# Sums over eight keys and values: VectorE's strided reduction replaced by GpSimd's additions of halves

**Profiler page.** The page is one execution under the profiler, slowest core; times in us unless marked ns, Lnnn a source line. Parts: engine busy times, 40 slices in busy tenths (PEclk is TensorE's granted clock), DMA queues, the critical chain, the costliest instruction groups (busy, mean ns, idle before and its releaser), DMA issues.

```text
span 1590.7 us, 20670 instructions
## 1 busy us (share of the span) xinstructions
PE 1551.3 (98%) x7612; PEld 1254.0 (79%) x7612; DVE 824.2 (52%) x1198; ACT 398.9 (25%) x707; POOL 134.5 (8%) x118
## 2 busy tenths in 40 slices
PE   6979999999999999999999999999999999999999
PEld 5758777787778777787888888888888888888887
DVE  6768787877877877778742333221212212222121
ACT  3322232322323223223232222221211212212121
POOL 2862000000000000000000076000000000000000
PEclk9989999999999999999999999999999999999999
DMA  7743222131312213132120032100101001011000
GB/s 225 240 148 88 78 65 59 56 86 38 104 38 77 79 36 109 33 86 63 32 77 11 1 119 67 53 24 30 53 0 53 29 23 53 0 53 53 0 27 27
DMA packets 80259, 99.06 MB, mean 62 GB/s; under 512 B 41824, under 2 KB 41824, under 8 KB 80224
## 3 DMA queue, kind: packets, MB, share of 16 engines
q1 hardware_dynamic: 75744, 83.90, 17.7%
q0 software_dynamic: 4480, 14.68, 3.0%
HBM read 68.16 MB, written 30.41 MB: 62 GB/s over the span
## 4 chain that ended last, share of the span: by engine, by line
PE 87%; DVE 8%; issue 2%; ACT 2%; DMA 1%; SPq 0%; DVEq 0%; ACTq 0%
PE ps L400 82%; PE ps L453 2%; DVE probs_t L797 2%; PE ps L425 2%; DVE act_l L824 1%; PE ps L412 1%; DVE g L816 1%; ACT g_h L609 1%; DVE probs L760 1%; DVE row_sum L769 1%; DMA io<-x_scratch 1%; DVE row_max L757 1%; ACT probs L619 0%; DVE slots L848 0%; DVE k_sum L737 0%
## 5 line engine op out<-in xcount | busy, mean ns | idle before, releaser
L400 PE MATMUL ps<-act_h,slots 128*128 128x512 f32 x2304 | 749.1, 391 | 0.0
L400 PEld LDWEIGHTS ps<-act_h,slots 128*128 128x128 f32 x2304 | 433.6, 188 | 90.3 <-issue 0.9
L400 PE MATMUL ps<-act_l,slots 128*128 128x512 f32 x1152 | 449.0, 390 | 0.0
L400 PE MATMUL ps<-g_h,slots 128*128 128x512 f32 x1152 | 387.7, 398 | 5.5 <-DVE g_l L811 5.5
L609 ACT ACTIVATE g<-ps 128x512 f32<-128x512 f32 x224 | 133.3, 595 | 612.9 <-PE ps L400 612.9
L400 PEld LDWEIGHTS ps<-g_h,slots 128*128 128x128 f32 x1152 | 217.7, 189 | 65.7 <-issue 9.6
L400 PEld LDWEIGHTS ps<-act_l,slots 128*128 128x128 f32 x1152 | 217.0, 188 | 44.2
L811 DVE TENSOR_TENSOR g_l<-g,g_h 128x512 fp32r<-128x512 f32 x216 | 160.9, 745 | 152.1 <-ACT g_h L609 152.1
L895 DVE TENSOR_TENSOR g<-g,ps 128x512 f32<-128x512 f32 x72 | 49.4, 686 | 355.2 <-ACT g L609 355.2
L400 PE MATMUL ps<-g_l,slots 128*128 128x512 f32 x576 | 226.3, 393 | 0.0
L609 ACT ACTIVATE g_h<-g 128x512 fp32r<-128x512 f32 x216 | 136.5, 632 | 287.5 <-DVE g L816 230.3
(11 more groups left out here) (53 smaller groups left out, 772.8 us busy)
## 6 DMA issues: line engine op xcount, KB each, us to landing
raw_k<-in_k SPq DMA_DIRECT2D x32, 288.0 KB
raw_v<-in_v SPq DMA_DIRECT2D x32, 288.0 KB
raw_q<-in_q SPq DMA_DIRECT2D x64, 144.0 KB
x_scratch<-x_pair SPq DMA_DIRECT2D x32, 288.0 KB, 2.1
io<-x_scratch SPq DMA_DIRECT2D x9, 1024.0 KB, 5.5
y_scratch<-io SPq DMA_DIRECT2D x36, 256.0 KB, 2.1
io<-y_scratch SPq DMA_DIRECT2D x9, 1024.0 KB, 5.1
out<-io SPq DMA_DIRECT2D x36, 256.0 KB, 2.1
```

What stands on the lines that cost most here:

```text
L400: last = pe.matmul(dst, s_, m_, start=start and j == 0 and e == 0, stop=stop and j == len(terms) - 1 and e == 2)
```

**Timings so far.**

| what | value |
|---|---|
| time, median of 3 (range) | 1589.05 us (1586.89 to 1589.22) |
| span of the profiled execution | 1590.7 us |
| TensorE matmuls busy | 1551.3 us (98%) |
| VectorE busy | 824.2 us (52%) |
| ScalarE busy | 398.9 us (25%) |
| GpSimd busy | 134.5 us (8%) |
| sums of keys, VectorE, 32 of 1942 ns | 62.1 us |

**Task.**

```python
# attention: q, k, v of shape (8, 8, 576, 64), fp32; keys and values averaged over groups of 8
k_p = k.reshape(B, H, 72, 8, D).mean(axis=3)
v_p = v.reshape(B, H, 72, 8, D).mean(axis=3)
attn = softmax(q @ k_p.T / sqrt(D))
x = (attn @ v_p), heads side by side            # 4608 tokens x 512
# first block: 512 -> 2048 -> 512
h = x @ w_in;  y = max(0.01 * h, h) @ w_out
# second block: 512 -> 1024 twice, product, 1024 -> 1024 -> 512
out = (((y @ w1) * (y @ w2)) @ w3) @ w_out2
```

**Modification.** GpSimd takes over both sums of every pair. Instead of one reduction over eight, it adds the upper half of the row to the lower half in place, twice, and writes the third sum out: three additions over 512, 256 and 128 elements in each of 72 partitions, each waiting for the one before. The first pair's sums stand at the start of GpSimd's program. GpSimd's loop over the weight slots is written out; behind the splits of slots 0, 2, 4 and 6 stand the key sums of pairs 1 to 4, and behind those of slots 1, 3, 5 and 7 their value sums. The sums of pairs 5 to 31 stand behind the last split of the 16. VectorE's calls are removed.

```diff
@@ -138,6 +138,8 @@
         fold_copied = sem("fold_copied")
         fold_stored = [sem("fold_stored0"), sem("fold_stored1")]
         qkv_in = sem("qkv_in")
+        key_sums = sem("key_sums")
+        value_sums = sem("value_sums")
         keys_pooled = sem("keys_pooled")
         values_pooled = sem("values_pooled")
         qk_turned = sem("qk_turned")
@@ -252,24 +254,50 @@
                                    ).then_inc(slot_ready, 1)
                 pool.wait_ge(slot_ready, fill + 1)
 
+            def add_rows(rows, out, halved, n, pooled):
+
+                pool.tensor_tensor(rows[:, :, 0:4 * D], rows[:, :, 0:4 * D], rows[:, :, 4 * D:8 * D], ALU.add
+                                   ).then_inc(halved, 1)
+                pool.wait_ge(halved, 2 * n + 1)
+                pool.tensor_tensor(rows[:, :, 0:2 * D], rows[:, :, 0:2 * D], rows[:, :, 2 * D:4 * D], ALU.add
+                                   ).then_inc(halved, 1)
+                pool.wait_ge(halved, 2 * n + 2)
+                pool.tensor_tensor(out, rows[:, :, 0:D], rows[:, :, D:2 * D], ALU.add).then_inc(pooled, 1)
+
+            def pool_keys(n):
+
+                pool.wait_ge(qkv_in, 4 * DMA * (n + 1))
+                if n:
+                    pool.wait_ge(qk_turned, n)
+                add_rows(raw_k, k_sum[:, :].rearrange("p (h d) -> p h d", h=2), key_sums, n, keys_pooled)
+
+            def pool_values(n):
+
+                if n:
+                    pool.wait_ge(pv_done, n)
+                add_rows(raw_v, v_sum[:, :, :], value_sums, n, values_pooled)
+
+            pool_keys(0)
+            pool_values(0)
             pool.wait_ge(wo2_ready, 4)
             load1(0, 0)
             load1(1, 1)
-            with pool.Fori(0, W3T // 2) as i:
-                s = i * 2
+
+            for s in range(0, STEPS - 2, 2):
+                n = s // 2 + 1
+                if s == W3T:
+                    pool.wait_ge(fold_done, F2 // P)
                 for half in range(2):
                     split(half, s + half, s + half)
                     load1(half, s + half + 2)
-
-            pool.wait_ge(fold_done, F2 // P)
-            with pool.Fori(W3T // 2, STEPS // 2 - 1) as i:
-                s = i * 2
-                for half in range(2):
-                    split(half, s + half, s + half)
-                    load1(half, s + half + 2)
+                    if n < EARLY:
+                        (pool_keys, pool_values)[half](n)
             for half in range(2):
                 split(half, STEPS - 2 + half, STEPS - 2 + half)
                 load2(half, half)
+            for n in range(EARLY, ALL_PAIRS):
+                pool_keys(n)
+                pool_values(n)
 
             last = (TILES - 1) * STEPS
             with pool.Fori(0, STEPS2 // 2 - 1) as i:
@@ -729,21 +757,6 @@
                 dve.sem_inc(counted, BASE)
             dve.memset(probs[:, :, :, SP:ROWS], 0.0).then_inc(zeros_set, 1)
 
-            def pool_keys(n):
-
-                dve.wait_ge(qkv_in, 4 * DMA * (n + 1))
-                if not (isinstance(n, int) and n == 0):
-                    dve.wait_ge(qk_turned, n)
-                dve.tensor_reduce(k_sum[:, :].rearrange("p (h d) -> p h d", h=2), raw_k[:, :, :].rearrange("p h (j d) -> p h d j", d=D),
-                                  AX_X, ALU.add).then_inc(keys_pooled, 1)
-
-            def pool_values(n):
-
-                if not (isinstance(n, int) and n == 0):
-                    dve.wait_ge(pv_done, n)
-                dve.tensor_reduce(v_sum[:, :, :], raw_v[:, :, :].rearrange("p h (j d) -> p h d j", d=D),
-                                  AX_X, ALU.add).then_inc(values_pooled, 1)
-
             def copy_q(n):
 
                 dve.wait_ge(qk_turned, n + 1)
@@ -836,7 +849,6 @@
                         dve.wait_ge(io_stored, BASE + 4 * DMA * tile)
                     dve.tensor_copy(io[:, m, :], ps[:, m, :]).then_inc(out_dve, 1)
 
-            pool_keys(0)
             for what, n, *more in start_plan():
                 if what == "split":
                     dve.wait_ge(wo2_high, n + 1)
@@ -849,7 +861,6 @@
                                           slots[:, W3T + n % 2, a, 0, :], ALU.subtract).then_inc(w3_ready, 1)
                 if what == "qk":
                     copy_q(n)
-                    pool_values(n)
                 if what == "scores":
                     shift(n)
                 if what == "normalize":
@@ -858,8 +869,6 @@
                         low_of_tile(0, None)
                 if what == "early_turn":
                     early_copy(n, more[0])
-                    if more[0] == 1:
-                        pool_keys(n + 1)
                 if what == "pv":
                     copy_x(n)
             leaky(0, 0)
@@ -885,8 +893,6 @@
                         shift(n)
                     if attend and j == 1:
                         turn_probs(n, 0)
-                    if attend and j == 2 and (f // 4 < pairs - 1 or pairs == PAIRS):
-                        pool_keys(n + 1)
                 copy_sums(t, STEPS * t + STEPS, True)
 
             def product(s, b):
```

**After the run.** The edit cost 3.0% of the run time.

The changed kernel takes 1636.78 us (median of four runs, 1633.65 to 1637.81) against 1588.47 us (median of four): ratio 1.0297, 95% interval 1.0281 to 1.0314, so 48 us slower. The forecast was 1615 us with a range of 1606 to 1627. The profiled execution has a span of 1634.7 us, 44.0 us more than that of before. The medians differ by 4 us more than the spans because the profiled execution of the kernel before was a long one: its span is 1590.7 us, where three other runs within 0.6 us of a median of 1588.73 us have spans of 1586.2 to 1586.8.

A forecast was written before the change was run, and what follows sets the result against it. TensorE was taken to bound the kernel, with the order of GpSimd's program deciding. A 28 us later start of the transposes minus 2 us credited for VectorE gave 26 us over 1589.05, about 1615 us, range 1606 to 1627.

The forecast's parts named there:

- the place of the sixth pair's key sums: In GpSimd's program, behind the last weight split: key sums end at 140 us, TensorE's transposes start some 28 us later.
- The terms of the sum: GpSimd's way to pair 5's key sums: start 29.5, sixteen rounds 83, eight sums 22, loads and later start 3: 137.5 us.
- the step that relieving VectorE gives back 2 us beside the first block: From 120 to 810 us TensorE waits only about 7.8 us for VectorE, so removing two reductions per pair gains 2 us.
- The strongest rival of the prediction: Beside the first block, VectorE relieved of about 3.9 us per pair lets each of 27 pairs be 1 us shorter: 1588 us.

The follow-up runs named there:

- run 1: Not a follow-up run: the words are part of "could run 1 us shorter", said of each of the 27 pairs beside the block.

**Why the prediction was right in its main cause and left out a second one.**

**The main cause of the 48 us, and right: the place of the sixth pair's key sums.** The prediction said that GpSimd would end the key sums of the sixth pair (number 5) at 140 us, since they stand behind the last of 16 weight splits, and that TensorE, which works strictly in order, would stop some 28 us at the transposes that need them. They ended at 140.5 us and TensorE stood still for 28.3 us. With the sums of pairs 5 to 7 moved between the splits, and nothing else, the kernel took 1610.5 instead of 1636.8 us. The terms of the sum held too: the prediction took 83 us for 16 rounds of split and load, 22 for the eight sets of three additions between them, and 3 for waits for loads and the later start; they were 83.4, 20.6 and 4.4 us. One step was not in the sum and came out right by what it left out: in the kernel before, GpSimd waited 9.64 us for the folds of w3 in front of its eleventh split.

```profile
95.76 1.04 POOL L247 CAST slots<-raw 128x1024 f32 x1 [9.64 <-PE ps L400]
```

In the changed kernel the eight sums fill that time and the wait is gone. With the sums of pairs 0 to 4 back on VectorE it was there again (10.18 us) and the stall was still 18.3 us, so the place behind the splits makes most of the stall even without those sums.

**Wrong: the step that relieving VectorE gives back 2 us beside the first block.** The prediction looked at what leaves VectorE (about 3.9 us per pair) and at TensorE's small waits for it (7.8 us in all), and credited a small gain. It put at nothing, without a reason, that GpSimd's additions, at their new moment, would lengthen VectorE's other instructions. That term was not -2 but +16 us, and it is what carried the time past the range. In the profiled executions the sum is 27.6 us that stay from the stall and 16.0 us from the six passages, the places where the block goes from one tile of 512 tokens to the next: 43.6 of the 44.0 us by which the spans differ. The other 4 us of the medians' 48.3 do not show in these two executions, as the profiled one of the kernel before was some 4 us longer than its median runs. The trace of before already held a sign: where GpSimd's splits ran beside the first tile, g_l took 2.54 us instead of 0.69.

```profile
114.08 2.37 POOL L250 TENSOR_TENSOR slots<-raw,slots 128x1024 f32 x1 [0.18 <-POOL slots L247]
114.46 2.54 DVE L811 TENSOR_TENSOR g_l<-g,g_h 128x512 fp32r<-128x512 f32 x1 [0.70 <-ACT g_h L609]
```

**How the passages got longer.** Inside a tile a pair's step takes 25.19 us before and after, as VectorE has slack there: g_l takes 0.83 us in many of these steps, beside GpSimd's third addition, and the step is no longer for it. At a passage VectorE has none: the split of the next tile (act_l), the rest of the transposed probabilities and then g_l, the low part of the block's hidden values, follow each other, and TensorE waits for that g_l, 0.91 us each time in the kernel before. In the changed kernel TensorE's product that ends a pair releases GpSimd's value sums at just that moment. GpSimd's first addition starts at 556.73 us and lasts 1.26; g_l, which subtracts two SBUF tensors, starts at 556.80, takes 1.73 us instead of 0.69 and ends 0.54 us after the addition. So it made hardly any progress until the addition was done. The Trainium skill says so in "SBUF — State Buffer", sections SBUF: two separate sides and Who interferes with whom: a VectorE instruction with two SBUF inputs contends with a GpSimd instruction that reads SBUF, and the one that starts first holds the shared port for the whole instruction. The 1.73 us against 0.69 agree with it, to 0.15 us: the end of the addition plus a whole 0.69 us would be 558.68 us, and g_l ended at 558.53. When the value sums were made to wait for VectorE's copy that stands behind g_l, g_l was 0.69 us again, the six waits fell from 11.7 to 5.5 us, and the kernel took 1623.5 instead of 1636.8 us.

**The wait cost more than its length.** At 558.6 us, after a wait of 1.96 us, TensorE was granted 0.56 of its clock over three microseconds, mostly its lower level of 1.2 GHz, and twelve matmuls took 4.60 us instead of 3.02. Five of the six passages show this (4.41 to 4.60 us), one of six did before. So the 16.0 us divide into 6.2 us more waiting for g_l, 1.5 for act_l, 0.7 for the transposed probabilities, and 5.9 (25.6 - 19.7) in the twelve matmuls behind the waits; 1.7 us are not assigned. The terms of 1.5, 0.7 and 1.7 us, 3.9 together, are near the 3.4 us by which VectorE's normalization was longer in these six steps, beside GpSimd's key sums; that this is their cause is not shown by a run of its own.

**The strongest rival of the prediction did not come about.** It held that each of the 27 pairs beside the block could run 1 us shorter with VectorE relieved. Inside the tiles none did (25.19 us before and after).

**What is left open.** With the sums of pairs 5 to 7 moved between the splits and the value sums held back as well, the kernel took 1598.1 us, 6 to 12 us above the kernel before by its interval. In its profiled execution 9.0 us lie in steps where VectorE's normalization meets key sums and splits (for example 1.41 us instead of 1.06 for one product) or TensorE had the lower clock; no run isolated them.

**What to carry to other kernels.**

When work moves to an idle engine, follow that engine's program order first: the first consumer behind the move waits for everything that stands ahead of it, and an in-order TensorE passes the whole wait on. Then ask at what moment each moved instruction is released, and which instruction of the other engine runs there: VectorE subtracting two SBUF tensors beside a GpSimd addition took 1.73 instead of 0.69 us. A meeting matters only where the slack is gone, so look at the tightest place of the period (here the passage between tiles), not at the mean, and delay the work that nobody waits for.

**What the runs showed of the hardware that was not expected.**

- GpSimd's additions in 72 partitions take 1.26 to 1.31 us for 512 elements, 0.72 to 0.74 for 256 and 0.45 for 128 where nothing lengthens them: by an estimate from these times about 2.2 ns per element and 0.18 us each.
- Both engines lose when they meet: g_l 0.69 to 1.73 us, and GpSimd's addition of 256 elements 0.73 to 1.06 us, that of 128 elements 0.45 to 1.15 or 1.16 us five times.
- Meetings of GpSimd's sums with a VectorE instruction that takes one input from PSUM cost nothing: 0.67 to 0.69 us in 32 of 32.
- A TensorE wait of 1.96 us was followed by the lower clock in five of six passages, one of 0.91 us in one of six.
